# A recurrence, a Fourier mixing and two MLPs in one kernel: a semaphore of its own for xs, weight splits in pieces, 36 warming matmuls first

**Profiler page.** The page is one execution under the profiler, slowest core; times in us unless marked ns, Lnnn a source line. Parts: engine busy times, 40 slices in busy tenths (PEclk is TensorE's granted clock), DMA queues, the critical chain, the costliest instruction groups (busy, mean ns, idle before and its releaser), DMA issues. The chain is left out here.

```text
span 1083.4 us, 48495 instructions
## 1 busy us (share of the span) xinstructions
PE 978.9 (90%) x21426; PEld 928.2 (86%) x21426; DVE 546.8 (50%) x947; ACT 353.6 (33%) x758; POOL 272.2 (25%) x245
## 2 busy tenths in 40 slices
PE   5899999999999856897899999999889999999995
PEld 4788888888888745786899999999789999999995
DVE  4467766677677428766644443443852333223330
ACT  3355555555555423222222222212221222112220
POOL 6355545555555403800500000002600000000000
PEclk9899999999999888899899999999899999999998
DMA  7245566555556344400200000002200000000000
GB/s 234 90 140 174 182 197 196 164 179 179 172 194 197 102 147 157 125 5 19 66 2 0 0 0 0 0 0 63 71 1 5 15 18 18 18 18 0 18 18 18
DMA packets 50279, 86.76 MB, mean 80 GB/s; under 512 B 6003, under 2 KB 29811, under 8 KB 50227
## 3 DMA queue, kind: packets, MB, share of 16 engines
q1 hardware_dynamic: 48834, 82.13, 23.7%
q0 software_dynamic: 816, 3.60, 1.1%
q10 hardware_dynamic: 576, 0.39, 0.1%
HBM read 70.37 MB, written 7.86 MB: 72 GB/s over the span
## 5 line engine op out<-in xcount | busy, mean ns | idle before, releaser
L1229 ACT ACTIVATE d_h_hi<-d_bank 128x384 fp32r<-128x384 f32 x96 | 47.2, 492 | 197.4 <-PE d_bank L1334 197.4
L1289 DVE SCALAR_TENSOR_TENSOR d_h_lo<-d_bank,d_h_hi 128x384 fp32r<-128x384 f32 x96 | 53.6, 558 | 75.8 <-ACT d_h_hi L1229 75.8
L1348 PE MATMUL d_bank<-w_hi,d_h_lo 128*128 128x320 f32 x288 | 89.0, 309 | 0.0
L1348 PE MATMUL d_bank<-w_hi,d_h_hi 128*128 128x320 f32 x288 | 89.0, 309 | 0.0
L1348 PE MATMUL d_bank<-w_lo,d_h_hi 128*128 128x320 f32 x288 | 88.9, 309 | 0.0
L1229 ACT ACTIVATE c_h_hi<-c_bank 128x384 fp32r<-128x384 f32 x80 | 37.4, 490 | 142.1 <-PE c_bank L1334 142.1
L1348 PE MATMUL c_bank<-w_hi,c_h_hi 128*128 128x320 f32 x240 | 74.8, 312 | 0.0
L1348 PE MATMUL c_bank<-w_hi,c_h_lo 128*128 128x320 f32 x240 | 74.1, 309 | 0.0
L1348 PE MATMUL c_bank<-w_lo,c_h_hi 128*128 128x320 f32 x240 | 74.1, 309 | 0.0
L780 POOL CAST w_hi<-stage 128x1280 fp32r<-128x1280 f32 (+2 forms) x13 | 15.6, 1197 | 216.7 <-DMA stage<-in_moe_w_ch 216.7
L1301 DVE TENSOR_TENSOR d_o<-d_bank,u_all 128x320 f32<-128x320 f32 x24 | 11.8, 492 | 111.0 <-PE d_bank L1348 111.0
(11 more groups left out here) (226 smaller groups left out, 2779.2 us busy)
## 6 DMA issues: line engine op xcount, KB each, us to landing
e_raw<-in_e SPq DMA_DIRECT2D x72, 256.0 KB, 4.3
r_raw<-in_c SPq DMA_DIRECT2D x24, 768.0 KB, 4.4
tok<-tok_of SPq DMA_DIRECT2D x24, 320.0 KB, 4.6
e_raw<-in_e SPq DMA_DIRECT2D x24, 260.5 KB, 3.9
va<-in_c SPq DMA_DIRECT2D x24, 160.0 KB, 4.5
vb<-in_c SPq DMA_DIRECT2D x24, 160.0 KB, 4.4
attention_out<-yout SPq DMA_DIRECT2D x96, 40.0 KB, 3.6
stage<-in_moe_w_ch POOLq DMA_DIRECT2D x4, 640.0 KB, 6.9
```

The source lines that it names most:

```text
L1229: nc.scalar.activation(h_hi[:, m, :], bank[m % 4][:, 0:TW], ACT.Relu).then_inc(h_hi_done, 1)
L1289: nc.vector.scalar_tensor_tensor(h_lo[:, m, :], bank[m % 4][:, 0:TW], 0.0, h_hi[:, m, :].bitcast(F32), ALU.max, ALU.subtract).then_inc(h_l ...
L1348: last = nc.tensor.matmul(bank[4 + t % 2][:, 0:E], lhs, rhs, start=(m == 0 and i == 0), stop=(m == NM - 1 and i == 2))
```

**Old kernel.**

| what | before |
|---|---|
| time, median of 3 | 1080.0 us (1078.45 to 1082.42) |
| the profiled execution, its time and span | 1085.17 us, span 1083.4 us |
| mean granted TensorE clock | 0.963 |
| TensorE busy | 978.9 us, 90% |
| VectorE busy | 546.8 us, 50% |
| ScalarE busy | 353.6 us, 33% |
| GpSimd busy | 272.2 us, 25% |
| TensorE busy from 190 to 270 us | 73.43 of 80 us |
| TensorE busy from 430 to 530 us | 80.30 of 100 us |
| TensorE busy from 600 to 830 us | 221.10 of 230 us |

**Reference program.**

```python
for t in range(S):                                   # S = 768, state (4, 8, 40, 40)
    y[:, :, t] = np.einsum('bhd,bhde->bhe', rt, state)
    Sa = np.einsum('bhde,bhe->bhd', state, at)
    state = state * wt[:, :, None, :] - np.einsum('bhd,bhe->bhde', Sa, bt)
    state = state + np.einsum('bhd,bhe->bhde', vt, kt)
...
X = np.fft.fft(np.fft.fft(x, axis=1), axis=2)
u = x + np.real(X)
un = (u - mean(u)) / np.sqrt(var(u) + 1e-06)
x = u + np.maximum(un @ w_ch1, 0) @ w_ch2            # 320 -> 1280 -> 320
...
h = np.maximum(x.transpose(0, 2, 1) @ w_tok1, 0) @ w_tok2     # 768 -> 256 -> 768
u = x + h.transpose(0, 2, 1)
out = u + np.maximum(u @ w_ch1, 0) @ w_ch2           # 320 -> 1536 -> 320
```

**Patch.** In the recurrence xs gets a semaphore that TensorE waits on and takes down (ready instead of done), and rhs_a waits for xs where it waited for m2; the wait for m2 goes to ut. VectorE's scan, which read the old semaphore, waits for y and for a new semaphore first_xs. GpSimd's at waits behind y instead of xs, and the clearing of a part of u_all moves from behind the first kt to behind the first at. The eight warming matmuls before the first abk become 36 ahead of the waits for the constants. Prefetch copies and subtracts in pieces of at most 320 columns. In the Fourier stage the q part is added from PSUM and not from its copy q_sb, with one more wait for TensorE.

```diff
-PORT_AFTER = {"at": ("xs", -1), "nt0": ("suff", 1), "mt0": ("decay", 1)}
+PORT_AFTER = {"at": ("y", -3), "nt0": ("suff", 1), "mt0": ("decay", 1)}
-WARM = {"abk": 8}
+WARM = 36
...
                 nc.gpsimd.tensor_tensor(dst[:, :, :], e_of(n, i), suff[n % 2][:, :, 1:], ALU.mult).then_inc(ready[name], 1)
-                if n == 0 and name == "kt":
-                    following.clear()
...
                 nc.gpsimd.tensor_tensor(at[:, :, :], e_of(n, 0), decay[:, :, 0:C], ALU.mult).then_inc(ready["at"], 1)
+                if n == 0:
+                    following.clear()
...
+                if n >= 4:
+                    dve.wait_ge(done["y"], n - 3)
                 if n >= 2:
-                    dve.wait_ge(done["xs"], n - 1)
+                    dve.wait_ge(first_xs, min(n - 1, 2))
                     dve.wait_ge(done["xs2"], n - 1)
...
-                nc.vector.tensor_tensor(xs[:, :, 0:D], xt[n % 2][:, :, :], suff[n % 2][:, :, 0:1].broadcast_to([P, H, D]), ALU.mult).then_inc(done["xs"], 1)
+                nc.vector.tensor_tensor(xs[:, :, 0:D], xt[n % 2][:, :, :], suff[n % 2][:, :, 0:1].broadcast_to([P, H, D]), ALU.mult).then_inc(ready["xs"], 1)
+                if n < 2:
+                    nc.vector.memset(spare[1][0:1, 0:1], 0.0).then_inc(first_xs, 1)
...
         pe.wait_ge(cleared, CLEARED)
+        keep_busy(WARM)
         pe.wait_ge(consts_in, 64)
...
             if name == "rhs_a":
-                take(n, "m2")
+                take(n, "xs")
                 take(n, "rhs_v")
...
-                    took(n, 4 * a + 2 * b + par, last, "m2", "rhs_v")
+                    took(n, 4 * a + 2 * b + par, last, "xs", "rhs_v")
...
+                take(n, "m2", 1)
                 for a in range(HA):
                     last = nc.tensor.transpose(out[:, a * P:a * P + P], u[:, 2 * a:2 * a + 2, :].rearrange("p b d -> p (b d)"), ident[:, :])
+                    took(n, a, last, ("m2", 1))
                 last.then_inc(filled["ut"], 1)
...
-                    keep_busy(WARM.get(name, 0))
...
+PIECE = 320
...
-                rows = hi.shape[0]
-                self.nc.gpsimd.tensor_copy(hi, self.stage[n % 2][0:rows, read]).then_inc(self.hi_done, 1)
+                rows, src = hi.shape[0], self.stage[n % 2][:, read]
+                pieces = [slice(c, min(c + PIECE, hi.shape[1])) for c in range(0, hi.shape[1], PIECE)]
+                for c in pieces:
+                    last = self.nc.gpsimd.tensor_copy(hi[:, c], src[0:rows, c])
+                last.then_inc(self.hi_done, 1)
                 gp.wait_ge(self.hi_done, self.parts_before(n) + k + 1)
-                self.nc.gpsimd.tensor_tensor(lo, self.stage[n % 2][0:lo_rows, read], hi[0:lo_rows].bitcast(F32),
-                                             ALU.subtract).then_inc(self.lo_done, 1)
+                for c in pieces:
+                    last = self.nc.gpsimd.tensor_tensor(lo[:, c], src[0:lo_rows, c], hi[0:lo_rows, c].bitcast(F32), ALU.subtract)
+                last.then_inc(self.lo_done, 1)
...
                         dve.wait_ge(added, base + add_count("p", t))
-                        ins = nc.vector.tensor_tensor(lower, lower, q_sb[:, t, :], ALU.add)
+                        ins = nc.vector.tensor_tensor(lower, unit("q", t)[1][:, 0:E], lower, ALU.add)
...
                         pe.wait_ge(q_done, HT * b + 1)
+                    elif (name, t) == ("q", 2):
+                        pe.wait_ge(added, base + add_count("q", 0))
```

More of the change, by code:

```diff
@@ L48 @@
           "sol3", "res1", "res2", "res3", "upd_k", "upd_b", "ut", "ru", "rv", "y_k", "y_b")
-DONE = ("suff", "total", "decay", "aa", "tokb", "tokk", "tokd", "xs", "xs2", "xt", "y")
-READY = ("bt", "kt", "at", "ak", "nt0", "mt0", "t_neg", "nn0", "n2", "n2t", "n4", "n4t", "n8", "m1", "m2", "m3", "xsd", "rhs", "du0", "du1",
+DONE = ("suff", "total", "decay", "aa", "tokb", "tokk", "tokd", "xs2", "xt", "y")
+READY = ("bt", "kt", "at", "ak", "nt0", "mt0", "t_neg", "nn0", "n2", "n2t", "n4", "n4t", "n8", "m1", "m2", "m3", "xs", "xsd", "rhs", "du0", "du1",
          "du2", "res1", "res2", "res3", "u", "ut", "ru", "rv", "rhs_v", "va", "vb", "r", "cp")
@@ L110, in attention @@
     stored = following.stored
-    rest_cleared = sem("rest_cleared")
+    rest_cleared, first_xs = sem("rest_cleared"), sem("first_xs")
     restart_in, consts_in, cleared, eye_done = sem("restart_in"), sem("consts_in"), sem("cleared"), sem("eye_done")
```

**Forecast.** The prediction took TensorE to bound the recurrence, with short waits in a fixed order of work. From 1080 us it took 9 for the wait, 1.5 for the start and 1.5 for pieces and q: 1068 us, range 1059 to 1077.

**Outcome.** Faster: a run takes 2.8% less time than it did.

The changed kernel took 1053.2 us against 1081.2 for the one before: ratio 0.972, 95% interval 0.966 to 0.978. Run again on another chip it took 1048.9 against 1085.9, ratio 0.967 (0.964 to 0.969). The forecast was 1068 us, between 1059 and 1077; the gain was two to three times the 12 us forecast.

The account below looks back on a forecast made before the run.

Parts of the forecast that it names:

- The wait and its place: Recurrence: matmuls of at and xs wait for VectorE's mt, 19.1 us in 23 waits; waiting for xs instead removes up to that.
- That leaves about 0.4 us of room, half of the 0.83: Recurrence: scan tied to e_raw, nt ending just before its transposes; only about 0.4 us kept in 23 groups, 9 us gained.
- Shorter pieces ... may give 1 to 2 us: First c_z, where VectorE delays TensorE 8.6 us during GpSimd's splits: shorter pieces and q from PSUM may give 1 to 2 us.
- The warming: Start: thirty-six warming matmuls from about 5.3 us let the first group run at the higher clock; 1 to 2 us gained.
- The way to the other side: Slow warming holds the first group 6 us, GpSimd's instructions cost 3, wait returns for nt: 1089 us; slower by over 0.5%: 0.05.

**Why the forecast had the direction and not the size.**

The main cause of the 28 us is the wait of TensorE for VectorE's update mt ahead of the matmuls of at and xs. It stood in every group of the recurrence with 0.83 us, and all of it went. With the recurrence's part alone in the kernel before, the time fell from 1083.8 to 1062.2 us, by 21.6. With GpSimd's weight splits in pieces alone it fell by 11.1 us. With q from PSUM alone, and with the 36 warming matmuls alone, the ratios were 1.000 and 1.001.

**The wait and its place: right.** The forecast took the 19.1 us as on the path, and named the order of VectorE's units as the reason why xs costs no new wait. In the trace after, no wait for mt is left; with the wait put back in the changed kernel the time was 1082.7 us and not 1053.2.

**"That leaves about 0.4 us of room, half of the 0.83": the step that failed.** The forecast held that VectorE's scan, tied to the landing of e_raw, would not come sooner, and that TensorE would wait for what hangs on the scan, the masks and nt, as soon as 0.4 us were taken. It kept 9 us of 19. The room was read off one group, in which nt ended 0.41 us before the transposes that need it and the scan had waited 1.30 us for e_raw. In the next group of the same trace (start us, us) nt ended 1.00 us before them:

```profile
230.44 1.24 DVE L370 TENSOR_TENSOR_SCAN suff<-e_raw,restart 128x520 f32<-128x520 f32 x1 [0.61 <-DMA e_raw<-in_e]
...
232.50 1.28 POOL L257 TENSOR_TENSOR nt<-aa,block 128x512 bf16<-128x512 f32 x1 [2.19 <-DVE aa L393]
...
234.78 0.38 PE L527 MATMUL ps<-eye_b,nt 64*64 64x64 bf16 x13
```

Over the 19 groups from 100 to 370 us the room was 0.15 to 1.56 us with a median of 0.99, more than the 0.83 that the change takes, and only three groups had less than 0.5. The scan waited for e_raw 12.8 us in 15 waits, 0.53 us for each of 24 groups; in the group that was read it began 4.79 us after e_raw's issue, where the next four began after 3.94, 3.93, 4.64 and 3.75 us. In the changed kernel the scan waits longer, 29.5 us in all, and still the steady group fell from 14.57 us to 13.8 on average; with the recurrence's part alone the kernel took 21.6 us less. But the room is now nearly used up: a useless operation of 0.48 us put on VectorE behind the scan made the recurrence 8 us longer, and one of 0.91 us 18 us, so that about 0.15 us a group is left. What late landings still took is the 0.1 to 0.5 us by which some groups exceed 13.65 us, some 2 us in all; with e_raw issued ahead of the stores they were gone.

**What a wait costs beyond its length: missing.** With the wait back, TensorE's gaps in a group were 0.99, 0.29 and 0.16 us, and in six groups the granted clock fell to its lower level behind them, which made each 1.1 to 1.3 us longer. Four useless matmuls in the first gap made that kernel 14.3 us faster (1068.5 us). In the profiled execution of the kernel before one group after 100 us shows the same, 15.8 us and not 14.57, so only a small part of the 21.6 us should be clock.

**"Shorter pieces ... may give 1 to 2 us": the term that was too small.** The forecast looked at one wait, for c_z ahead of the first MLP, 8.6 us, which became 7.5; together with q from PSUM it counted 1.5 us. It didn't look at single durations. In the token mixing VectorE's subtraction t_x_lo of 128x320, both inputs in SBUF, took 0.94 us on average and up to 3.25, where the addition of the same size with a PSUM operand took 0.48; beside it GpSimd ran subtractions of 1280 columns, 3.0 us each. TensorE waited there 6.0 us. With the pieces alone t_x_lo took 0.71 us, and the kernel 11.1 us less: about 6 us of it in the token mixing and 5 in the Fourier stage, where the longest f_fold_lo, of 128x960 and with both inputs in SBUF too, fell from 3.88 to 1.83 us. The longest t_x_lo was 3.25, 1.87, 1.17 and 0.82 us for pieces of 1280, 640, 320 and 160 columns, each a little under its own 0.48 us and one GpSimd subtraction of that size (3.01, 1.67, 0.97 and 0.62 us): VectorE waits out the GpSimd operation that is running. GpSimd itself got slower, 286.7 us busy after 272.2, and that cost nothing, as it isn't on the path.

**The warming: counted 1.5 us, worth nothing.** Its mechanism was read rightly: the matmuls of at with bt began at 15.05 us and ran 0.69 us for 32, not 1.13. But alone the 36 warming matmuls gave a ratio of 1.001. Gaps of up to 2 us in the middle of TensorE's units stand behind them; as such gaps stand in the kernels with eight as well, whether they are what takes the gain back is not shown. Together on one chip, the changed kernel took 1048.9 us and the same with the eight old matmuls 1046.0.

**The way to the other side** (warming slow throughout, GpSimd's extra instructions, the wait back as one for nt) did not come about in any of its three terms: the 36 matmuls took 9.9 us, the pieces made the kernel faster by themselves, and of the removed wait about a tenth came back, the 2 us above.

**What to carry to other kernels.**

Before an expected gain is cut down by a "new wait", read the room in all turns of the loop, not in one; a turn in which a transfer came late and nobody waited is evidence of room, not of a limit. A cheap test of room is a filler of known length on the engine in question, read in the stage it stands in: here it cost the recurrence 8 us, while the rest of the kernel differed by as much as 6 us between two profiles of one kernel, so that the whole time didn't show it. Compare equal-sized VectorE operations with and without a PSUM operand: if the one with two SBUF inputs is slower, look for long GpSimd operations beside it and cut them. A short wait of TensorE that returns in each turn can cost more than its length, through the clock.

**What the runs showed of the hardware that was not expected.**

- With the wait for mt put back into the changed kernel, gaps of 0.99, 0.29 and 0.16 us within a group of 14.7 us were followed, in six groups, by some 3 us at a granted clock of 1.2 GHz; with the first gap filled by useless matmuls none of the steady groups showed it.
- In the same run one more semaphore wait of TensorE ahead of the same matmuls, on xs, which had long been ready, went with a gap of 0.99 us in place of 0.83: they started 0.26 us after the end of mt and not 0.10. No run has this wait as its only change.
- Cutting GpSimd's subtraction of 1280 columns (3.0 us) in four made it 0.97 us each, 3.9 us in all, and still the kernel was 11 us faster: the longest VectorE subtraction with both inputs in SBUF beside it fell from 3.25 to 1.17 us.
